# On the queue that stores slot results, the loads for the next visit go ahead of the store

### What does this kernel compute?

```python
x = attention(q, k, v)                       # 1536 tokens x 512
noisy = x @ w_gate + log1p(exp(x @ w_noise)) * noise
top2 = argpartition(-noisy, 2, axis=1)[:, :2]
for e in range(8):                           # 512 -> 1024 -> 512
    for k in range(2):
        mask = top2[:, k] == e
        h = maximum(x[mask] @ w1[e], 0)
        out[mask] += top2_w[mask, k, None] * (h @ w2[e])
h = out @ w_in                               # 512 -> 2048
y = (h * tanh(softplus(h))) @ w_out
```

### What was edited?

In the loop over the slots on the SP queue, the wait for the slot's result and its store move from before the loads of raw weights to behind them. Nothing else differs: the same transfers, the same semaphores and counts, the same buffers.

```diff
@@ for t in range(SLOTS), on the SP queue
-                sp.wait_ge(y_ready, t + 1)
-                sp.dma_start(y_dram[t * P:(t + 1) * P, :], y_sb[:]).then_inc(y_stored, 16)
                 if t == 2:
                     sp.wait_ge(due_ready, 1)
                     sp.wait_ge(left_routed, 1)
                     load_raw(0)
                 if t in VISIT_IN and VISIT_IN[t] + 1 < VISITS:
                     load_raw(VISIT_IN[t] + 1)
+                sp.wait_ge(y_ready, t + 1)
+                sp.dma_start(y_dram[t * P:(t + 1) * P, :], y_sb[:]).then_inc(y_stored, 16)
```

### What does the profiler show before the change?

One profiled execution on the slowest core, in us unless ns is written; L12 is line 12 of the kernel. 1 busy time (PEld: TensorE's weight loads), 2 busy tenths in 40 slices (PEclk: granted clock), 3 DMA queues, 4 the chain that ended last, 5 costly groups with the idle time before them and its releaser, 6 DMA issues.

```text
span 740.3 us, 13231 instructions
## 1 busy us (share of the span) xinstructions
PE 731.2 (99%) x4232; PEld 582.6 (79%) x4232; DVE 495.6 (67%) x925; ACT 288.4 (39%) x629; POOL 294.8 (40%) x297
## 2 busy tenths in 40 slices
PE   8999999999999999999999999999999999999997
PEld 6888878887777777777768768878888888888886
DVE  6889986555444445444434545589998888888877
ACT  7898722040400400404012042556645545444443
POOL 6799816882731731745619076801110110000000
PEclk9999999999999999999999999999999999999999
DMA  5897423787666666667869585302111010010001
GB/s 179 281 306 218 131 58 121 254 273 275 245 204 230 248 201 231 240 223 280 291 235 311 182 285 171 118 11 58 30 28 58 21 37 1 2 57 1 1 0 57
DMA packets 65139, 113.85 MB, mean 154 GB/s; under 512 B 20272, under 2 KB 22192, under 8 KB 65072
## 3 DMA queue, kind: packets, MB, share of 16 engines
q1 hardware_dynamic: 47280, 65.40, 25.9%
q10 hardware_dynamic: 13600, 33.96, 13.8%
q0 software_dynamic: 4192, 13.64, 6.2%
HBM read 98.82 MB, written 14.16 MB: 153 GB/s over the span
## 4 chain that ended last, share of the span: by engine, by line
PE 94%; DVE 3%; ACT 2%; DMA 1%; issue 0%; ACTq 0%; DVEq 0%; POOLq 0%
PE bank L1876 19%; PE bank L1858 19%; PE bank L1936 16%; PE bank L1958 11%; PE bank L1963 6%; PE bank L1685 4%; PE bank L1843 4%; PE bank L1789 3%; PE bank L1652 3%; PE bank L1666 2%; PE bank L1697 2%; PE bank L1782 2%; PE bank L1928 1%; PE bank L1762 1%; ACT probs L842 0%; DMA xg<-x_dram,token_idx 0%
## 5 line engine op out<-in xcount | busy, mean ns | idle before, releaser
L932 ACT ACTIVATE wgt<-stage 128x1024 f32 (+1 forms) x64 | 61.7, 1046 | 264.5 <-PE bank L1876 258.2
L1876 PE MATMUL bank<-wgt,hT 128*128 (+1 forms) x624 | 155.9, 399 | 0.0
L1858 PE MATMUL bank<-wgt,xT 128*128 (+1 forms) x612 | 152.9, 398 | 0.0
L731 POOL TENSOR_TENSOR wgt<-stage,wgt 128x1024 f32 (+1 forms) x56 | 132.3, 2405 | 36.7 <-ACT wgt L932 33.6
L1858 PEld LDWEIGHTS bank<-wgt,xT 128*128 128x128 f32 x612 | 111.7, 188 | 35.7 <-issue 13.4
L1936 PE MATMUL bank<-x2T,wgt 128*128 128x512 f32 (+1 forms) x588 | 138.2, 385 | 0.0
L1876 PEld LDWEIGHTS bank<-wgt,hT 128*128 128x128 f32 x624 | 113.4, 188 | 21.8
L1936 PEld LDWEIGHTS bank<-x2T,wgt 128*128 128x128 f32 x588 | 108.7, 188 | 22.1 <-issue 0.2
L1958 PE MATMUL bank<-wgt,gT 128*128 128x512 f32 x384 | 97.3, 392 | 0.9 <-ACT gT L1018 0.8
L1958 PEld LDWEIGHTS bank<-wgt,gT 128*128 128x128 f32 x384 | 71.3, 188 | 16.2 <-issue 1.7
L1498 DVE TENSOR_SCALAR h<-bank 128x512 f32<-128x512 f32 x52 | 36.0, 691 | 70.6 <-PE bank L1858 70.0
(11 more groups left out here) (256 smaller groups left out, 1055.4 us busy)
## 6 DMA issues: line engine op xcount, KB each, us to landing
raw<-in_moe_w SPq DMA_DIRECT2D x128, 256.0 KB, 5.7
stage<-in_moe_w ACTq DMA_DIRECT2D x48, 512.0 KB, 5.2
stage<-in_moe_w SPq DMA_DIRECT2D x16, 512.0 KB, 5.2
y_dram<-y_sb SPq DMA_DIRECT2D x26, 256.0 KB, 3.9
stage<-in_moe_w_in ACTq DMA_DIRECT2D x8, 512.0 KB, 5.7
stage<-in_moe_w_out ACTq DMA_DIRECT2D x8, 512.0 KB, 5.3
v_in<-in_v SPq DMA_DIRECT2D x8, 384.0 KB
out<-o_sb SPq DMA_DIRECT2D x11, 256.0 KB, 2.4
```

Source lines behind the costliest of these rows:

```text
L731: nc.gpsimd.tensor_tensor(cols(parity, 1, u * UNIT, UNIT), stage[:, u, :], cols(parity, 0, u * UNIT, UNIT).bitcast(fp32), ALU.subtract).th ...
L932: nc.scalar.activation(cols(parity, 0, u * UNIT, UNIT), stage[:, u, :], ACT.Copy).then_inc(rounded, 1)
L1858: ins = T.matmul(HA[half][:], xT[:, a, c, :], cols(par, b, c * F + half * 512, 512), start=c == 0 and n == 0, stop=c == NC - 1 and n == 2)
L1876: ins = T.matmul(bank[5][:], hT[:, a, c, :], cols(par, b, NC * UNIT + c * DM, DM), start=c == 0 and n == 0, stop=c == F // P - 1 and n == 2)
```

### What were the times without the change?

| what | value |
|---|---|
| time, median of 3 runs | 741.95 us |
| time of the profiled execution | 742.36 us |
| span of its profile | 740.3 us |
| TensorE busy | 731.2 us, 99% of the span |
| chain that ended last | TensorE 94%, VectorE 3%, ScalarE 2%, DMA 1% |
| from 150 to 455 us | TensorE busy 305.00 of 305.00 us, granted clock 1.00, DMA 72%, 245 GB/s |
| loads of `raw`, issue to landing | 128 of 256 KB, median 5.7 us |
| stores of `y_sb`, issue to landing | 26 of 256 KB, median 3.9 us |
| two copies to `y_sb` with a visit between | begin at 215.01 and 229.43 us |

### Faster or slower?

Slower: a run takes 1.1% more time than it did.

| | before | after | ratio, 95% interval |
|---|---|---|---|
| first measurement | 741.79 us, 4 runs | 750.57 us (746.56 to 752.04), 4 runs | 1.0106 [1.0089, 1.0124] |
| second | 741.73 us, 11 runs | 749.75 us (746.40 to 750.00), 6 runs | 1.0096 [1.0082, 1.0111] |

The kernel became 1.0% slower, some 8 us: 8.8 and 8.0 us by the medians, 7.9 and 7.1 by the ratios, which are not the quotients of the medians. 746.0 us with a range up to 747.4 had been forecast. The profiled execution of the first measurement took 749.79 us, with a span of 747.9 us, 7.6 more than before.

A forecast was written before the change was run, and what follows sets the result against it. TensorE was taken to bound the slots, busy for all of 150 to 455 us, so a wait on it reaches the end whole: 742 + 4 = 746.0 us, range 743.2 to 747.4.

The forecast's parts named there:

- the price of the wait: TensorE in slot 4, waiting for h: stands still about 4 us once, and nothing later gives that back.
- after an ordinary visit there is room: Result copies 14.4 us apart: the store lands before the next copy or a little into VectorE's idle time.

The follow-up runs named there:

- second trace: The unmodified changed kernel, profiled again beside the kernel with 16 added matmuls on the same chip; this execution took 750.00 us, the runs' median 749.75 us.

### Why was the prediction right in kind and too small?

**The main cause.** The store of slot 2's result, put behind the eight loads of the first visit, landed 11.0 us after its issue instead of 2.9. There is one result buffer, so VectorE's copy of slot 3 waited 8.92 us for it; VectorE works in program order, so the eviction of h for slot 4 stood behind the copy; and TensorE, which waited for nothing in these slots before, stood still for 4.16 us. With the copies of slots 3 and 14 sent to another buffer, and every transfer left in its new place, the kernel took 741.83 us where the kernel before took 742.22 on the same chip, a ratio of 0.9997 [0.9983, 1.0012]: the wait for the buffer, with what followed from it, is the whole loss.

**What was right.** The prediction said that a store behind these loads lands after them, at about 166.8 us, and that TensorE then loses about 4 us once in slot 4. The last load landed at 166.3, the store at 167.9, and TensorE lost 4.3 us there against the kernel before (164.60 to 169.32, less 0.40 that it was late already). The landing had been put 1.1 us too early: in the trace before, the store of slot 3 landed 1.4 us behind the last load, and the same distance from 166.3 gives 167.7, not 166.8. The loss came out close even so, because 0.40 of the 1.1 us was the late start, which TensorE shared. The Trainium skill says in "DMA: Bandwidth & Descriptors", section "Queues, rings and completion order", that each DMA engine takes descriptors in the order of its ring, while completion in that order is not promised. The trace fits the first half, the store landing 1.6 us after the last load ahead of it; in what order the engines took the descriptors it does not show, and no run tests the second half. With the first visit's loads alone ahead of the store the kernel took 747.40 us, a ratio of 1.0064, more than half of the loss.

**The first step that failed: the price of the wait.** The prediction counted only the time in which TensorE stands still, about 4 us, and put what comes behind it at nothing. The trace shows a second price: the granted clock fell during the 4.16 us of standing still and was 0.58 in the 6.2 us behind it, so that work which had taken 3.40 us took 5.91, 2.5 us more. That the standing still is the reason was tested: with 16 matmuls added in the place of the wait, whose result nobody reads, the granted clock stayed at 1.00 and the kernel took 746.59 us, beside 749.75 for the changed kernel on the same chip; by the ratios the two are 2.2 us apart, and their intervals barely part (from 1.0082 up, and up to 1.0080). The Trainium skill says in "TensorE: Matmul & The Clock Gate", section "What's actually happening", that the array's clock is gated to 1.2 GHz when the engine has been idle and that activity releases it to 2.4. The trace agrees: 0.82 while it stood still, 0.58 behind it, 1.00 from 175.5 us on; in a second trace of the changed kernel the clock read 1.00 through the wait of 4.06 us and 0.72 in the stretch behind it. Not every execution pays it: of ten of the changed kernel, the eight whose mean granted clock was 0.995 to 0.997 took 748.19 to 752.04 us, and the two at 0.999 and 1.000 took 746.56 and 746.40, which is within what had been forecast. In all ten executions with the matmuls added it was 0.999 or 1.000.

**The second step that failed: "after an ordinary visit there is room".** The prediction expected no loss from the later visits, since two copies lie 14.4 us apart there, and set slot 3 apart because no visit lengthens it, but slots 6, 10, 14 and 20 have none either, and each follows a slot with loads. VectorE waited for a store at all four, 2.48, 3.58, 6.05 and 3.15 us. Without the wait it had been idle for 2.07 us ahead of such a copy and for 2.03 us ahead of the next eviction, about 4.1 us together; three of the four waits are shorter than that and cost nothing. The one of 6.05 us, in slot 14, exceeds it by 2, and TensorE has some 0.5 of its own: 1.43 us late, with an idle time of 1.28. The store that it waits for went out 7.6 us after its copy (307.02 to 314.62), where those of slots 5, 9 and 19 went out after 5.0 to 5.7 us: the loads ahead of it started later and took longer to issue (5.74 us instead of about 4), and they are the ones that read new expert numbers first. It then landed 10.7 us after its issue, against 9.7 to 10.1 for the three others; the weights of the next set arrived in the same stretch, with a DMA share of 0.98 to 1.02 from 313 to 327 us, but that this made the landing later was not tested. With the loads of the first visit put back and the others ahead, the kernel took 743.96 us, a ratio of 1.0022 [1.0010, 1.0035].

**How the parts add up.** In the first trace of the changed kernel: 0.40 us late from the start, 4.32 by the long wait, 2.51 by the clock, 1.43 by the second wait, less 1.1 given back in the third layer, 7.6 us of span. Of these the forecast held the long wait alone. By the ratios of the runs, the loads of the first visit alone ahead of the store cost 4.7 us and those of the others alone 1.6; their sum of 6.3 is below the 7.1 to 7.9 us of the two measurements of the whole, within the intervals.

**What stays open.** In the kernel before, TensorE waited 0.85 us in the third layer for the tile `gT`, and in the first trace of the changed kernel it did not. In the second trace of the changed kernel the wait was there again, 0.84 us, and only 0.3 us were given back between slot 15 and the end, so the 1.1 us are not a fixed effect of the change. Why some executions keep their clock is not shown: neither of the two of the changed kernel that kept it was profiled, so a shorter wait in them, like the 2.42 us seen with the first visit's loads alone ahead, is as possible as another reason.

### What carries over to other kernels?

Before a store is moved behind loads on its queue, look for who waits until it has landed: with a single buffer behind an engine that works in program order, the store's landing is on the path of everything that this engine does next. Another buffer takes it off that path: with two copies sent elsewhere the late stores cost nothing (741.83 us beside 742.22), though they gained nothing either. Compare the landing of the last load ahead of it with the idle time that the waiting engine has, and do it for every kind of step, the short steps first, not for the usual one. Where the wait reaches TensorE, count its standing still and then look in the trace at the granted clock behind it; here that was 1.6 and 2.5 us on top of 4 in two traced executions.

### What did the runs show of the hardware?

A wait of 4.16 and one of 4.06 us on TensorE were followed by a stretch of 6.2 us at a mean granted clock of 0.58 and 0.72; waits of 2.42 us and of 1.28 us were followed by 1.00. Filled with matmuls of no use down to 0.30 us of standing still, the same place kept 1.00, and the kernel with more work was the faster one, by 3.2 us in the medians and 2.2 in the ratios.

In the kernel before, 25 of the 26 stores of 256 KB on the SP queue landed 2.0 to 5.2 us after their issue; the one of slot 3, issued 4.4 us after the last of eight loads of 256 KB that were still on their way, took 7.2. In the changed kernel the 16 stores with eight such loads issued right ahead of them took 5.1 to 11.0 us.
